# An attention tile's matmul groups in another order, with the state carry on ScalarE

### Which function is being tuned?

```python
def _attn_ref(r, k, v, w, u):                 # r, k, v: (4, 8, 768, 48); w, u: (8, 48)
    B, H, S, D = r.shape
    state = np.zeros((B, H, D, D), dtype=np.float32)
    y = np.zeros_like(r)
    for t in range(S):
        kt, vt, rt = (k[:, :, t], v[:, :, t], r[:, :, t])
        cur = np.einsum('bhd,bhe->bhde', u[None] * kt, vt)
        y[:, :, t] = np.einsum('bhd,bhde->bhe', rt, state + cur)
        state = w[None, :, :, None] * state + np.einsum('bhd,bhe->bhde', kt, vt)
    return y.astype(np.float32)

def reference(**kwargs):
...
    attn_out = _attn_ref(**attn_kwargs)
    x = attn_out.transpose(0, 2, 1, 3).reshape(B * S, H * D)     # 3072 x 384
    x = _moe_ref(x=x, **moe_kwargs)      # skip test, 8 experts 384 -> 1024 -> 384, top 1
    return _moe2_ref(x=x, **moe2_kwargs) # 384 -> 2048, h * tanh(softplus(h)), -> 384
```

### What was edited?

TensorE's program for a tile becomes: scores, transposes of keys, transposes of the x_out before, gate, keys by values, from the chunk, bonus of the next tile, from the state. The gate uses three full matmuls where it had six halves. The tiles of the first chunk now do the whole work of the others, on a zeroed state. The scaling of the state moves from one VectorE operation to four ScalarE activations with a scale per partition, one for each pair of heads; the state has one buffer instead of two, `state_sum` two instead of one, `dec` and `x_out` four instead of three, `xb` two instead of three. Semaphores get a lead so that each wait has one form; the tiles are written out, as before.

```diff
...
@@ -118,11 +119,11 @@
         k_row = sb("k_row", [P, 2, DM])
         prod = sb("prod", [P, 2, PAIRS, P])
         att = sb("att", [P, 2, 2, PAIRS, HALF])
-        state = sb("state", [P, B, 2, DM])
+        state = sb("state", [P, B, DM])
         half_state = sb("half_state", [P, 2, DM])
-        state_sum = sb("state_sum", [P, DM])
+        state_sum = sb("state_sum", [P, 2, DM])
         v_bonus = sb("v_bonus", [P, 2, DM])
-        xb = sb("xb", [P, XS, DM + H])
+        xb = sb("xb", [P, XBS, DM + H])
         x_out = sb("x_out", [P, XS, DM])
 
...
@@ -222,6 +226,9 @@
             sp.dma_start(w_col[:], w_cols).then_inc(w_col_loaded, 16)
             load_rk(0)
             load_kv(0)
+            for s in (att_ready, k_row_ready, sum_ready, x_ready, xb_ready):
+                sp.sem_inc(s, LEAD)
+            sp.sem_inc(state_ready, B * LEAD)
             load_rk(1)
             load_kv(1)
             load_rk(2)
...
@@ -329,11 +339,11 @@
                 nc.vector.tensor_tensor(dec[:, j % DECS], rk_in[:, n], pow_rk[:], ALU.mult).then_inc(dec_ready, 1)
 
             def result(j):
-                dve.wait_ge(y_done, 2 * (j + 1))
+                dve.wait_ge(y_done, j + 1)
                 dve.wait_ge(v_bonus_ready, j + 1)
                 if j >= XS:
                     dve.wait_ge(x_stored[j % XS], store_done(j - XS))
-                    dve.wait_ge(turned, j - XS + 3)
+                    dve.wait_ge(turned, j - XS + 2)
                 nc.vector.tensor_tensor(x_out[:, j % XS], ps_y[:, 0:DM], v_bonus[:, j % 2],
                                         ALU.add).then_inc(x_ready, 1)
 
@@ -346,25 +356,15 @@
             def half_way(j):
                 b, c = ORDER[j]
                 dve.wait_ge(kv_done, 4 * (j + 1))
-                if c == 0:
-                    nc.vector.tensor_copy(half_state[:, j % 2], ps_kv[:, 0, 0:DM]).then_inc(half_ready, 1)
-                else:
-                    dve.wait_ge(state_ready, j - B + 1)
-                    nc.vector.tensor_tensor(half_state[:, j % 2], ps_kv[:, 0, 0:DM], state[:, b, c % 2],
-                                            ALU.add).then_inc(half_ready, 1)
+                dve.wait_ge(state_ready, j + 1)
+                nc.vector.tensor_tensor(half_state[:, j % 2], ps_kv[:, 0, 0:DM], state[:, b],
+                                        ALU.add).then_inc(half_ready, 1)
 
             def summed(j):
                 dve.wait_ge(half_ready, j + 1)
-                if j >= 1:
-                    dve.wait_ge(state_ready, j)
-                nc.vector.tensor_tensor(state_sum[:], ps_kv[:, 1, 0:DM], half_state[:, j % 2], ALU.add).then_inc(sum_ready, 1)
-
-            def carried(j):
-                b, c = ORDER[j]
-                dve.wait_ge(sum_ready, j + 1)
-                nc.vector.tensor_tensor(state[:, b, (c + 1) % 2].rearrange("p (q e) -> p q e", q=PAIRS),
-                                        state_sum[:].rearrange("p (q e) -> p q e", q=PAIRS),
-                                        times(POW + 1, 2 * D), ALU.mult).then_inc(state_ready, 1)
+                if j >= 2:
+                    dve.wait_ge(state_ready, min(j - 1, NT - B) + B * LEAD)
+                nc.vector.tensor_tensor(state_sum[:, j % 2], ps_kv[:, 1, 0:DM], half_state[:, j % 2], ALU.add).then_inc(sum_ready, 1)
 
             def low_in(j):
                 dve.wait_ge(hi_ready, j + 1)
...
@@ -392,12 +396,9 @@
                 half_way(j)
                 if j + 2 < NT:
                     decayed(j + 2)
-                if ORDER[j][1] + 1 < NC:
-                    summed(j)
+                summed(j)
                 if j >= 1:
                     low_in(j - 1)
-                if ORDER[j][1] + 1 < NC:
-                    carried(j)
                 if j == 2:
                     dve.wait_ge(w_line_loaded, 16)
                     nc.vector.tensor_scalar(w_kept[:], w_line[:], 1 / SAFE_DECAY, SAFE_DECAY, ALU.min,
@@ -426,19 +427,29 @@
                 nc.scalar.activation(w_in_piece(wout_hi, j), w_stage[:, j % WS, 1], ACT.Copy).then_inc(hi_ready, 1)
 
             def store(j):
-                act.wait_ge(x_ready, j + 1)
+                act.wait_ge(x_ready, j + 1 + LEAD)
                 act.dma_start(x_rows[row(j) * P:(row(j) + 1) * P, :], x_out[:, j % XS]).then_inc(x_stored[j % XS], 16)
 
             def turned_out(j):
-
-                lo = 0 if j >= 1 else DM
-                hi = DM + H if j + 1 < NT else DM
-                act.wait_ge(turned, j + 2)
-                if j >= 2:
-                    act.wait_ge(v_bonus_ready, j - 1)
-                if j >= XS + 1:
-                    act.wait_ge(gated, j - XS)
-                nc.scalar.activation(xb[:, (j + 1) % XS, lo:hi], ps_xb[:, lo:hi], ACT.Copy).then_inc(xb_ready, 1)
+                act.wait_ge(turned, j + 1)
+                if j < NT:
+                    act.wait_ge(bonus_done, j + 1)
+                if j >= XBS:
+                    act.wait_ge(v_bonus_ready, j - XBS + 1)
+                    act.wait_ge(gated, j)
+                hi = DM + H if j < NT else DM
+                nc.scalar.activation(xb[:, j % XBS, 0:hi], ps_xb[:, 0:hi], ACT.Copy).then_inc(xb_ready, 1)
+
+            def carried(j):
+                b, c = ORDER[j]
+                act.wait_ge(sum_ready, j + 1 + LEAD)
+                act.wait_ge(half_ready, j + 1)
+                act.wait_ge(state_read, j + 1)
+                for q in range(PAIRS):
+                    cols = slice(q * 2 * D, (q + 1) * 2 * D)
+                    ins = nc.scalar.activation(state[:, b, cols], state_sum[:, j % 2, cols], ACT.Copy,
+                                               scale=w_pow[:, POW + 1, q:q + 1])
+                ins.then_inc(state_ready, 1)
 
             def key_rows(j):
                 act.wait_ge(k_turned, j + 1)
@@ -448,14 +459,14 @@
                                      ps_k[:].rearrange("p (q g d) -> p q g d", q=PAIRS, g=2)[:, :, :, 0:D],
                                      ACT.Copy).then_inc(k_row_ready, 1)
 
-            key_rows(0)
-            turned_out(-1)
+            act.wait_ge(decay_ready, 1)
             for j in range(NT):
+                key_rows(j)
                 if j >= 1:
                     store(j - 1)
                 turned_out(j)
-                if j + 1 < NT:
-                    key_rows(j + 1)
+                if j >= 1 and ORDER[j - 1][1] + 1 < NC:
+                    carried(j - 1)
                 high(j)
             store(LAST)
             turned_out(NT)
@@ -464,118 +475,109 @@
 
         @block.tensor
         def _(pe):
...
+            def at(c, b):
+                return c * B + b
+
+            def scores(c, b):
+                pe.wait_ge(dec_ready, at(c, b) + 1)
+                pe.wait_ge(att_ready, at(c, b) + LEAD)
                 for q in range(PAIRS):
                     for a in range(2):
                         half = slice(a * HALF, (a + 1) * HALF)
                         for g in range(2):
                             rows = slice(g * SLOT, g * SLOT + D)
-                            mm = nc.tensor.matmul(ps_att[half, g, q * HALF:(q + 1) * HALF], dec[rows, j % DECS, 1, q, half],
-                                                  dec[rows, j % DECS, 0, q, half], start=True, stop=True)
+                            mm = nc.tensor.matmul(ps_att[half, g, q * HALF:(q + 1) * HALF], dec[rows, b, 1, q, half],
+                                                  dec[rows, b, 0, q, half], start=True, stop=True)
                             if q == PAIRS - 1:
                                 mm.then_inc(att_done, 1)
 
...
+            def turn_keys(c, b):
+                pe.wait_ge(k_row_ready, at(c, b) + LEAD)
+                for q in range(PAIRS):
+                    mm = nc.tensor.transpose(ps_k[:, q * P:(q + 1) * P], dec[:, b, 1, q, :], ident[:])
+                mm.then_inc(k_turned, 1)
+
+            def turn_before(c, b):
+                pe.wait_ge(x_ready, at(c, b) + LEAD)
+                pe.wait_ge(xb_ready, at(c, b) + LEAD)
+                for n in range(KT):
+                    mm = nc.tensor.transpose(ps_xb[:, n * P:(n + 1) * P], x_out[:, (b - 1) % XS, n * P:(n + 1) * P], ident[:])
+                mm.then_inc(turned, 1)
+
+            def bonus(c, b):
+                pe.wait_ge(prod_ready, at(c, b) + 1)
+                pe.wait_ge(xb_ready, at(c, b) + LEAD)
+                for q in range(PAIRS):
+                    for a in range(2):
+                        half = slice(a * HALF, (a + 1) * HALF)
+                        mm = nc.tensor.matmul(ps_xb[half, DM + 2 * q:DM + 2 * q + 2], prod[:, b % 2, q, half],
+                                              u_pair[:, q, :], start=True, stop=True)
+                mm.then_inc(bonus_done, 1)
+
+            def key_values(c, b):
+                pe.wait_ge(k_row_ready, at(c, b) + 1 + LEAD)
+                pe.wait_ge(kv_loaded[b], c * 16 + 16)
+                pe.wait_ge(sum_ready, at(c, b) + LEAD)
```

(137 more changed lines are left out.)

18 lines of the change are left out of this document (7 added, 11 removed).

### Where does the old version spend its time?

The page is one execution under the profiler, slowest core; times in us unless marked ns, Lnnn a source line. Parts: engine busy times, 40 slices in busy tenths (PEclk is TensorE's granted clock), DMA queues, the critical chain, the costliest instruction groups (busy, mean ns, idle before and its releaser), DMA issues.

```text
span 788.6 us, 16125 instructions
## 1 busy us (share of the span) xinstructions
PE 709.3 (90%) x6650; PEld 645.5 (82%) x6650; DVE 538.6 (68%) x571; ACT 393.3 (50%) x443; POOL 120.1 (15%) x128
## 2 busy tenths in 40 slices
PE   5898998914999999929799999999999999999997
PEld 5787887803999999927789888898998889899886
DVE  7989598675666766622687776567777766677776
ACT  1222132201455555504686656676666657666670
POOL 5556365312122222210000000000000000000000
PEclk9889599955999999969899999999999999999999
DMA  8657466205666566711010001011001101000101
GB/s 232 160 153 196 144 171 177 80 12 189 200 238 234 196 199 234 239 66 40 1 41 0 17 25 40 0 40 40 0 0 40 40 0 40 0 1 1 42 0 41
DMA packets 35862, 70.31 MB, mean 89 GB/s; under 512 B 3850, under 2 KB 25372, under 8 KB 35810
## 3 DMA queue, kind: packets, MB, share of 16 engines
q1 hardware_dynamic: 29760, 58.60, 24.1%
q0 software_dynamic: 2304, 6.23, 2.2%
q10 hardware_dynamic: 3746, 4.74, 1.8%
HBM read 57.82 MB, written 12.58 MB: 89 GB/s over the span
## 4 chain that ended last, share of the span: by engine, by line
PE 48%; DVE 4%; ACT 2%; issue 1%; ACTq 0%; DVEq 0%
PE ps_h L1331 8%; PE ps_h L1333 8%; PE ps_h L1332 8%; PE ps_res L1347 8%; PE ps_res L1348 8%; PE ps_res L1349 8%; PE ps_h L1322 1%; ACT h L1405 1%; DVE n L1459 1%; DVE n L1457 1%; DVE g_lo L1463 1%; ACT e L1409 0%; DVE g_hi L1461 0%; DVE e L1470 0%; DVE n L1474 0%
## 5 line engine op out<-in xcount | busy, mean ns | idle before, releaser
L1347 PE MATMUL ps_res<-wout_hi,g_hi 128*128 128x384 f32 x352 | 120.9, 344 | 4.2 <-DVE g_lo L1449 4.2
L1405 ACT ACTIVATE h<-ps_h 128x512 f32<-128x512 f32 x96 | 56.6, 598 | 129.4 <-PE ps_h L1333 107.9
L1348 PE MATMUL ps_res<-wout_lo,g_hi 128*128 128x384 f32 x352 | 120.3, 342 | 0.0
L1349 PE MATMUL ps_res<-wout_hi,g_lo 128*128 128x384 f32 x352 | 120.2, 342 | 0.0
L1331 PE MATMUL ps_h<-x_hi,win_hi 128*128 128x512 f32 x288 | 114.2, 397 | 1.9 <-DVE x_lo L1435 1.4
L1332 PE MATMUL ps_h<-x_lo,win_hi 128*128 128x512 f32 x288 | 114.2, 397 | 0.0
L1333 PE MATMUL ps_h<-x_hi,win_lo 128*128 128x512 f32 x288 | 114.2, 396 | 0.0
L1470 DVE TENSOR_SCALAR e<-h 128x2048 f32<-128x2048 f32 x24 | 29.5, 1227 | 85.3 <-ACT h L1405 85.3
L1474 DVE SCALAR_TENSOR_TENSOR n<-e 128x2048 f32<-128x2048 f32 x24 | 55.0, 2293 | 45.6 <-ACT e L1409 45.6
L1347 PEld LDWEIGHTS ps_res<-wout_hi,g_hi 128*128 128x128 f32 x352 | 67.0, 190 | 5.3 <-DVE g_lo L1449 4.6
L1348 PEld LDWEIGHTS ps_res<-wout_lo,g_hi 128*128 128x128 f32 x352 | 67.0, 190 | 0.7
(11 more groups left out here) (178 smaller groups left out, 1555.0 us busy)
## 6 DMA issues: line engine op xcount, KB each, us to landing
w_in<-in_moe_w SPq DMA_DIRECT2D x18, 1536.0 KB, 6.8
rk_in<-in_rk_cols SPq DMA_DIRECT2D x42, 192.0 KB, 4.0
w_stage<-in_ffn_pieces SPq DMA_DIRECT2D x24, 256.0 KB, 3.0
v_in<-in_v_rows SPq DMA_DIRECT2D x24, 192.0 KB, 4.1
x_rows<-x_out ACTq DMA_DIRECT2D x24, 192.0 KB, 3.8
x<-x_rows SPq DMA_DIRECT2D x6, 768.0 KB, 4.5
out_rows<-res SPq DMA_DIRECT2D x24, 192.0 KB, 1.9
rk_in<-in_rk_cols SPq DMA_DIRECT2D x3, 512.0 KB, 5.4
```

Of the source, the lines that this page charges most:

```text
L1347: nc.tensor.matmul(dst, g_hi[:, q % 2, f, toks], wout_hi[:, at, :], start=lead, stop=False)
L1348: nc.tensor.matmul(dst, g_hi[:, q % 2, f, toks], wout_lo[:, at, :], start=False, stop=False)
L1349: mm = nc.tensor.matmul(dst, g_lo[:, q % 2, f, toks], wout_hi[:, at, :], start=False, stop=end)
L1405: nc.scalar.activation(h2[:, q % 2, f, :], ps_h2[f][:], ACT.Copy).then_inc(h2_ready[f], 1)
```

### How long did it take before?

| what | value |
|---|---|
| time, median of 3 runs (lowest to highest) | 787.76 us (786.55 to 795.3) |
| the profiled execution: its time, its span | 790.37 us, 788.6 us |
| busy over the span | PE 709.3 us (90%), DVE 538.6 us (68%), ACT 393.3 us (50%), POOL 120.1 us (15%) |
| mean granted TensorE clock over the span | 0.939 |
| granted clock in the first ten slices of 19.7 us, in tenths | 9 8 8 9 5 9 9 9 5 5 |
| data moved in the first eight slices | 232 160 153 196 144 171 177 80 GB/s |

### What was predicted before the run?

A loop through VectorE and TensorE was taken to bound the tile at 4.7 us; gains of 10 and 5 us, first-chunk losses and one or two us for the clock made 15 us: 772.5 us, range 758 to 783 us.

### Did it help?

The edit cost 2.2% of the run time.

| kernel | median (lowest to highest), us | over the kernel before, with 95% interval |
|---|---|---|
| before | 787.15 (785.0 to 795.3) | |
| changed | 806.62 (803.12 to 819.34) | 1.0222 [1.0164, 1.0279] |
| changed, measured a second time | 798.23 (793.5 to 803.29) | 1.0121 [0.999, 1.0252] |
| changed, a third time, in five rounds | 795.32 (790.9 to 809.06) | 1.0116 [1.0059, 1.0174] |

The change makes the kernel 1 to 2% slower. The ratios compare, for each kernel, only the executions within 1.5% of its fastest, and the medians take all, so for kernels whose times spread widely the two differ.

The account below looks back on a forecast made before the run.

Parts of the forecast that it names:

- the loop of about 4.7 us: Attention tile: VectorE from half-way state to x_out (about 3.2), TensorE's transposes, gate, keys by values (about 1.3), with semaphores 4.7 us.
- The removed cost: Scaling of the state (the carry) leaves VectorE: 1.56 us a tile, so VectorE's own work falls to about 3.6 us.
- TensorE's 4.4 us: TensorE per attention tile: 4.83 us less gate matmuls, tile-shape change and waiting for x_out gives about 4.4 us.
- a saving for fewer changes of tile shape: TensorE's order within a tile: one change of tile shape less, saving 0.1 to 0.2 us a tile.
- The forecast saving of 0.2 us for half of the gate's matmuls: Gate group on TensorE: half of its matmuls go, saving about 0.2 us a tile.
- At the low clock: Attention tiles at the low clock or waiting for TensorE: a gain of about 0.8 us each, 5 us in all.
- Gain per tile times tiles: Attention at full clock: some 16 tiles gain 0.6 to 0.7 us each, 10 us of the 15 us forecast.
- a loss of 0.3 us each: The four first-chunk tiles: each loses 0.3 us in state matmuls.
- ScalarE's four copies: State scaling on ScalarE: four short activations, perhaps 1.2 us on top of 1.8 a tile, off the path.
- The way named as the strongest to a slower kernel: The clock in the attention: nine more tiles at the low level, 3.2 us each, would cancel the gain, giving 800 us.

Follow-up runs that it names:

- one more small change: The kernel before with the state carry alone on ScalarE and, besides, VectorE's four small operations on w_kept and safe_sum in tile 22: 788.27 us, 0.9992 of before.

### Why was the prediction wrong?

**The cause.** The change was forecast 2% faster (772.5 us) and is 1 to 2% slower (806.62 us in the first measurement, against 787.15). Its tiles at full clock became a loop in which VectorE and TensorE wait for each other, 5.69 us long, where two clean tiles before stood 5.18 us apart, because VectorE's decay of r and k lies in that loop and is held up by GpSimd: it takes 2.06 us in place of 1.22. With that one operation placed ahead of the half-way state, everything else as changed, the clean period was 4.83 us and the kernel stood at 0.999 and 0.998 of the kernel before in two measurements, beside 1.022, 1.012 and 1.012 for the change. With GpSimd's work kept out of the loop instead, and both other engines' orders as changed, it was 4.83 us and 1.003.

**How much of the loss that is.** The loop is the largest part and not all of it. At equal recorded clock, an estimate from all executions, the changed kernel is 13 us slower than the kernel before, and 4 to 6 us stay with the decay early: the loop costs 7 to 9 us. The rest fits the start. In all three profiles of the changed kernel the third x_out came 6.3 to 6.6 us late (37.45 us against 31.11 in the first), and with the decay early still 5.6 and 6.5 us late: by the lengths of the matmul groups the changed kernel's first tiles ran at the slow pace until about 31 us, and those of the kernel before until about 20 us. The kernel with the decay early makes up for it with shorter tiles, 5.05 to 5.30 us in the mean at full clock against 5.55 before. That breaking the loop gives back the whole excess rests on the ratios; by the medians of all executions in five rounds (795.32 us changed, 793.89 with the decay early, 790.39 before) that is not shown.

**The step that failed: the loop of about 4.7 us.** The prediction had seen the loop (keys by values, half-way state, decay, state sum, weight part, x_out, its transposes, gate, keys by values) and summed it with a decay of 1.2 us. It came to 5.69 us. In the trace after, the decay takes 2.06 us: GpSimd's product starts 0.3 us before it, and the decay ends 1.1 us after the product does. With GpSimd kept out of the loop the decay took 1.215 us, the weight part 0.415 and the period was 4.83 us. The term was mis-sized by 0.85 us a tile, of the 1.0 us by which the loop came out longer. The Trainium skill, SBUF — State Buffer, section "SBUF: two separate sides", calls the port pair that GpSimd and VectorE share an exclusive lock, taken for a whole instruction, also against a VectorE operation with two SBUF inputs. The trace agrees: the decay (two SBUF inputs) takes 2.06 us beside GpSimd and 1.22 alone, while the half-way state and the state sum, with one input in PSUM, stay at 0.55 us throughout.

**The removed cost was not the carry's own.** The prediction took 1.56 us off VectorE. With the carry put back on VectorE in the new order it took 0.55 us, 0.47 to the next operation; the other 1.1 us had been the collision with GpSimd, which hit the carry because that was what ran then. Taking the carry away left the collision, and it went to the decay. With GpSimd made to wait for the decay it went on to the weight part (0.48 to 1.25 us) and the period stayed at 5.61. The price of the old line was read as the work's, and it was mostly the neighbour's.

**TensorE's 4.4 us.** The prediction let TensorE's need per tile fall from 4.83 to 4.4 us, with a saving for fewer changes of tile shape that no row of before shows. This was too low; the need stayed at 4.83 us. Group by group at full clock, from start to start:

| group | old order, carry alone moved, us | new order, decay early, us |
|---|---|---|
| scores | 0.53 | 0.63 |
| key transposes | 0.58 | 0.49 |
| x_out transposes | 0.48 | 0.32 |
| gate | 0.45 | 0.67 |
| keys by values | 0.58 | 0.39 |
| from the chunk | 0.86 | 1.05 |
| bonus | 0.53 | 0.48 |
| from the state | 0.82 | 0.79 |

Both sum to 4.8. The forecast saving of 0.2 us for half of the gate's matmuls was a loss of 0.2: three full ones take 0.67 us, and six halves took 0.46 in the same place. With the six halves back in the new order the period was 4.71 us, so the order itself saves 0.1 us and the full gate spends it. The Trainium skill, TensorEngine Tiling (Array Packing), section "Key Properties", says that changing the tiling mode drains the engine. The x_out transposes took 0.42 us where a group of another shape followed and 0.32 where one of the same shape did, which agrees and puts the change at about 0.1 us in this place.

**At the low clock** the prediction had tiles gain 0.8 us. They lose 0.34 (8.69 against 8.35 us), and the gate alone takes 0.47 us more: 1.22 us against 0.75.

**Gain per tile times tiles.** The prediction gave 16 tiles a gain of 0.6 to 0.7 us each. Its own periods, 5.18 and 4.7 us, give 0.48. And the clean 5.18 us between two x_out held only five times or so in the 24 tiles of the kernel before: the mean tile at full clock took 5.55 us, with stops of TensorE of about 1 us for which the profile names no wait, and other tiles lay in stretches at the low clock. So even a clean period of 4.83 us was worth little: 0.994 of before with the carry alone moved, 0.999 when measured with one more small change, 0.998 with the new order and the decay early, and not the 2% forecast. For the four first-chunk tiles the prediction had a loss of 0.3 us each; the start lost 6.3 us.

**What was right.** ScalarE's four copies, forecast at 1.2 us and off the path, take 1.16 us, and the profile shows nothing that waits for them. The way named as the strongest to a slower kernel, longer stretches at the low clock, makes single executions slower but is not the cause by what is recorded: the low time recorded up to the last x_out was 34 us in the kernel before and 34 us in the first profile of the changed one, and in a second profile 24 us, with the span still 12 us longer (800.5 against 788.6) and the period at 5.69 again. The unrecorded slow pace of the first tiles is a low clock too, and to that extent the named way did come true, as the smaller part.

**What stays open.** What the stops of about 1 us in TensorE are was not tried, nor why the first tiles of the changed kernel stay longer at the slow pace, nor why the share of low clock differs so much between executions of one kernel. How the excess of the first measurement (2.2%) over the later ones (1.2%) came about is not settled; the intervals nearly meet.

### What carries over to other kernels?

Before taking an operation off an engine, ask what it costs when its neighbour is quiet: here 0.55 us of 1.62, and the rest fell on another operation. An in-order engine that serves a loop should do its look-ahead work (here the decay for two tiles ahead) in the place where it waits, not between the input that it waits for and the output that others wait for: one moved line took the clean period from 5.69 to 4.83 us and, by the ratios, 1.4% off the time on one chip. The shortest period that a trace shows is not the mean: here 5.18 stood beside 5.55 us, and a gain per tile has to be counted from the mean. A small group between a producer on another engine and its consumer is cover, and moving it shows the latency that it hid.

### What did the runs show of the hardware that was not expected?

- GpSimd's operations are lengthened by the collision too: its weight part took 1.72 us where it began during the decay, and 0.91 us with the decay moved ahead.
- The granted clock in the profile reads 1.00 from 20 to 28 us in the changed kernel, yet TensorE did only 137 matmuls there, against 204 in the kernel before, and x_out followed x_out after 8.68 us, as in the stretch recorded at 0.50 (8.69). Four key transposes took 1.11 us there, as at 0.50, against 0.66 at full clock. In this trace the pace of the matmuls tells the level, up to the first change that is recorded, and the record does not.
- In the kernel before, TensorE was busy for 1.67 us of the 4 from 28 to 32 us, and the clock was low from about 33.5 to 47 us. In the changed kernel it was busy for 1.94 us of the 4 from 36 to 40 us, and the clock was low from about 38 to 65 us. With the small VectorE operations moved out of tile 2 (and the decay early), that stretch did not occur in the profile, and others came at about 77 and 128 us.
- Three full gate matmuls (128 rows x 128 columns of stationary, 9 output columns) cost more than six halves (128 x 64): 0.67 against 0.46 us for the group at full clock.
